# Fused attention and two MLPs on one core: P times V of a head pair issued in four pieces in place of seven

### What does this kernel compute?

```python
scores = scale * np.matmul(q, k.transpose(0, 1, 3, 2))
thresh = np.max(scores, axis=-1, keepdims=True) - tau
scores = np.where(scores >= thresh, scores, -1000000000.0)
scores = scores - np.max(scores, axis=-1, keepdims=True)
attn = np.exp(scores)
attn = attn / (np.sum(attn, axis=-1, keepdims=True) + 1e-09)
attn_out = np.matmul(attn, v)                  # then x = [B*S, H*D]
...
h = x @ w_in;  g = where(h >= 1, h, where(h <= -1, 0, (h + 1) ** 2 / 4));  x = g @ w_out
h = x @ w_in2; g = h - np.tanh(h);                                         out = g @ w_out2
```

### Which lines change?

Only the table that places the key blocks is changed. A key of `PIECE_AT` is the tile number within a pair, its value the row group and the key blocks that are issued there.

```diff
-    PIECE_AT = {1: (0, (0, 1)), 2: (0, (2,)), 3: (0, (3, 4)),
-                5: (1, (0,)), 6: (1, (1,)), 7: (1, (2,)), 8: (1, (3, 4))}
+    PIECE_AT = {1: (0, (0, 1, 2)), 3: (0, (3, 4)), 5: (1, (0, 1)), 7: (1, (2, 3, 4))}
```

### What did one profiled run look like?

How to read it: one execution, slowest core, us unless ns; L and a number is a source line. 1 busy time by engine, 2 the same in 40 slices (tenths; PEclk the granted TensorE clock), 3 DMA queues, 4 the chain that set the end, 5 groups by cost and what they waited for, 6 DMA issues and landing times.

```text
span 1121.7 us, 17096 instructions
## 1 busy us (share of the span) xinstructions
PE 1095.4 (98%) x6128; PEld 927.2 (83%) x6128; DVE 647.5 (58%) x1483; ACT 428.3 (38%) x819; POOL 324.2 (29%) x379
## 2 busy tenths in 40 slices
PE   4999999999999999999999999999999999999998
PEld 4777787778768888888889998988888888899997
DVE  5888888888956554454455578743433433433432
ACT  4888888888834332232233232211111111111111
POOL 4867676767775300000000048440000000000000
PEclk9999999999999999999999999999999999999999
DMA  6443434243234000000000013110010010010101
GB/s 133 98 102 65 97 76 85 65 96 84 52 94 150 1 1 1 1 1 1 1 1 1 1 51 119 57 39 0 1 38 1 1 38 1 1 38 1 29 1 29
DMA packets 92705, 46.18 MB, mean 41 GB/s; under 512 B 58832, under 2 KB 84432, under 8 KB 92624
## 3 DMA queue, kind: packets, MB, share of 16 engines
q1 hardware_dynamic: 92624, 45.10, 16.3%
HBM read 30.93 MB, written 4.72 MB: 32 GB/s over the span
## 4 chain that ended last, share of the span: by engine, by line
PE 90%; DVE 6%; ACT 2%; issue 1%; DMA 1%; SPq 0%; ACTq 0%; DVEq 0%
PE ps_h L938 33%; PE ps_y L964 33%; PE ps_scores L833 8%; PE ps_o L917 8%; PE ps_pt L847 5%; PE ps_rem L804 3%; DVE neg_max L669 1%; DVE act_out L712 1%; DVE g_lo L725 1%; PE ps_rem L852 1%; DVE g_hi L722 1%; ACT mid L562 1%; DVE mid L709 1%; DMA k_stack<-k_stack 0%; ACT q_stack L506 0%
## 5 line engine op out<-in xcount | busy, mean ns | idle before, releaser
L938 PE MATMUL ps_h<-x_halves,w_late 128*128 128x512 f32 (+1 forms) x1440 | 316.0, 368 | 0.0
L938 PEld LDWEIGHTS ps_h<-x_halves,w_late 128*128 128x128 f32 x1440 | 263.7, 188 | 36.2
L565 ACT ACTIVATE act_out<-ps_h 128x512 f32<-128x512 f32 (+1 forms) x80 | 44.5, 556 | 330.8 <-PE ps_h L938 327.6
L964 PE MATMUL ps_y<-g_hi,w_late 128*128 128x512 f32 (+1 forms) x480 | 146.7, 368 | 2.9 <-DVE g_lo L725 2.9
L964 PE MATMUL ps_y<-w_late,g_hi 128*128 128x512 f32 x432 | 142.2, 390 | 0.0
L716 DVE TENSOR_TENSOR act_out<-ps_h,act_out 128x512 f32<-128x512 f32 (+1 forms) x80 | 51.0, 638 | 145.8 <-ACT act_out L565 145.8
L669 DVE TENSOR_REDUCE neg_max<-ps_scores 128x1 f32<-128x576 f32 x144 | 103.3, 753 | 44.2 <-PE ps_scores L833 43.7
L722 DVE CAST g_hi<-act_out 128x512 fp32r<-128x512 f32 (+1 forms) x160 | 74.5, 466 | 90.4 <-PE ps_y L964 87.1
L382 POOL TENSOR_SCALAR prob<-prob,row_inv 128x576 f32<-128x576 f32 x144 | 106.2, 749 | 69.9 <-DVE row_inv L701 66.7
L725 DVE TENSOR_TENSOR g_lo<-act_out,g_hi 128x512 fp32r<-128x512 f32 (+1 forms) x160 | 120.6, 754 | 5.5
L515 ACT ACTIVATE expd<-ps_scores,neg_max 128x576 f32<-128x576 f32 x144 | 102.1, 742 | 45.5 <-DVE neg_max L669 45.5
(11 more groups left out here) (88 smaller groups left out, 1612.8 us busy)
## 6 DMA issues: line engine op xcount, KB each, us to landing
k_stack<-k_stack SPq DMA_DIRECT2D x32, 288.0 KB, 4.0
w_raw<-in_moe_w_in_dram SPq DMA_DIRECT2D x24, 256.0 KB, 2.8
w_raw<-in_moe_w_out_dram SPq DMA_DIRECT2D x24, 256.0 KB, 3.0
out_dram<-xy SPq DMA_DIRECT2D x18, 256.0 KB, 3.0
qk_raw<-in_q_dram SPq DMA_DIRECT2D x15, 288.0 KB, 4.1
qk_raw<-in_k_dram SPq DMA_DIRECT2D x15, 288.0 KB, 4.7
v_keys<-in_v_dram SPq DMA_DIRECT2D x32, 128.0 KB, 2.2
w_raw_late<-in_moe_w_in_dram SPq DMA_DIRECT2D x8, 256.0 KB, 5.3
```

Source lines behind the costliest of these rows:

```text
L938: last = nc.tensor.matmul(ps_h[:, c % 2, 0:width], w_in_block(w, c, kt), x_halves[:, x, kt, 0:width], start=kt == 0 and (w, x) == (0, 0), ...
L964: last = nc.tensor.matmul(o, stays, moves, start=c == 0 and (w, g) == (0, 0), stop=c == NC - 1 and (w, g) == (1, 0))
```

### How fast was the old version?

| | |
|---|---|
| time, median of 3 runs | 1124.94 us (1123.64 to 1124.95) |
| profiled execution: its time, its span | 1123.62 us, 1121.7 us |
| TensorE matmuls busy in the span | 1095.4 us (98%) |
| 60 to 200 us (attention): TensorE, VectorE, ScalarE busy of 140 us | 139.02, 121.66 (409 instructions), 117.30 |
| granted TensorE clock, all stretches | 1.00 |

### Faster or slower?

The edit hardly moved the run time (+0.25%).

| | before | after |
|---|---|---|
| time, median of 15 runs each | 1124.99 us (1123.64 to 1125.7) | 1127.84 us (1126.59 to 1128.6) |
| ratio, 95% interval | | 1.0025 [1.0017, 1.0033] |
| profiled execution, span | 1121.7 us | 1125.8 us |

What follows compares the result with a forecast made beforehand. TensorE was taken to set the pace, busy 139 of 140 us in the attention. Seven times 1.05 us of waits less 0.44 us saved gave about +4.2 us: 1129.1 us, range 1125.8 to 1131.2.

Steps and rivals of the forecast that it cites:

- The place: Every second pair, recurring every 37.2 us: steps (4,5) and (6,7) each gain a key block, step (8,0) loses two.
- The rival: From the experiments: fewer, larger pieces cost by themselves, about +1.4 us for one piece of three key blocks; no chance given.
- a wait of 0.9 us: Step (8,0): TensorE stands about 0.9 us before the scores of tile 1, until the mask of tile 8 ends.
- 0.15 more: Before tile 2: TensorE stands some 0.15 us more, as that tile's mask takes longer than the scores in front.
- The empty step: Step (8,0) lasts 4.42 us; without its 1.30 us of P times V, TensorE has 3.1 us of work.
- The mask: Step (8,0): VectorE's mask of tile 8 takes 0.82 us and ends near 4.0 us into the step.
- That 0.2: VectorE's chain in step (8,0): two thresholds and signals, estimated at 0.2 us.
- The 0.24 us wait for ScalarE: Step (4,5): TensorE's wait of 0.24 us goes, with more P times V in front.
- Merging five pieces into four: P times V: opening a piece costs up to 0.4 us, of which 0.2 is taken as saved.
- The sum: Whole kernel: seven times (1.05 - 0.44), about +4.2 us.
- The drain: The one recurrence after the scores, filled with MLP matmuls: hardly changes.
- The strongest way to the other side: Step (8,0): VectorE's maximum begins earlier, so only savings remain, 7 x 0.44, 1121.9 us; faster was given 0.08.

### Why was the prediction right, and which of its terms were off?

The main cause of the 2.85 us: the new places take both key blocks of P times V out of the step that holds tile 8 and the next pair's tile 0. TensorE, which sets the pace, had work for 4.42 us in that step, called step (8,0) below. Now it is done after 3.25 us and then waits 0.80 us for VectorE's mask of tile 8, since the next scores need one of the two score buffers that exist. The trace after has eight such waits, 6.6 us in all, where the one before has one of 0.8 us.

- **The place.** The prediction held that the order of instructions changes only in every second pair, and that the loss lies in step (8,0). With the new places for the first row group alone the kernel took 1125.07 us (before, in the same rounds: 1124.88), with periods as long as before; for the second group alone, which empties step (8,0), it took 1127.74 us, the whole loss.
- **The mechanism.** With one of the two key blocks left in the step the kernel took 1124.17 us, and the repeating wait was gone. With all of the change, and VectorE's two maxima of that step taken over half of the keys, the wait fell from 0.80 to 0.45 us and the time to 1125.11 us; the same halved maxima in the kernel before moved it to 1124.62 us, no difference beyond the noise. So the wait for VectorE's chain, not the size of the pieces, makes the loss. The rival was that larger pieces cost by themselves. But the pieces of the change cost nothing that shows once VectorE is quicker, and with the first row group alone, which has one of the two pieces of three blocks, the period stays at 37.21 us.
- **The wait, sized.** Forecast were a wait of 0.9 us in front of the next scores, those of tile 1, and 0.15 more before those of tile 2; measured were 0.80, and 0.15 in the score records behind the wait (1.45 for 1.30 us). The empty step was put at 3.1 us of TensorE work and has 3.25. The mask was put at 4.0 us into the step, and the scores right behind it; the mask ended at 3.9 and the scores began at 4.05. That this came out so near is in part luck, since errors in the chain offset each other: the maximum began 1.44 us into the step and not 1.53, and the two took 1.34 us up to the thresholds and not 1.43, while the two thresholds took 0.30 and the scores began 0.15 behind the mask, where 0.2 stood for both. That 0.2 rested on an average of 0.06 us for VectorE's small operations, which the listing of its lines in that stretch doesn't bear out: a threshold alone takes 0.21 us.
- **The savings, sized.** The 0.24 us wait for ScalarE in the step with tiles 4 and 5 went, as forecast. Merging five pieces into four was put at 0.2 us and saved 0.22: the records of P times V in one pair add up to 5.96 us before (1.08, 1.52, 0.76, 1.30, 1.30) and 5.74 after (1.52, 1.08, 1.30, 1.84).
- **The terms that were off.** The sum was 4.2 us, 0.6 for each of seven periods of two pairs; measured was 0.49 a period, 37.21 to 37.71 us (0.80 and 0.15 lost, 0.24 and 0.22 saved). So the wait was put 0.1 us too long. In the last step (8,0) it is 1.05 us, 0.25 more. Together this makes the 3.7 us that the traces show from the first step (8,0) to the last scores (275.17 us before, 278.86 after).
- **The term that was put at nothing.** The drain is the stretch behind the last scores, where the rest of P times V stands between MLP matmuls. It was said to hardly change, but it gave some of the loss back: from the last pair of score tiles to the hidden matmuls behind the first projections it takes 30.99 us before (306.34 to 337.33) and 30.53 after (310.88 to 341.41), with four pieces in place of five. The gain goes with the second row group: with its new places alone the stretch takes 30.55 us, with those of the first alone 31.25. The kernel before with the halved maxima took 31.32 there, so the gain may be as large as 0.8 us; why these differ from 30.99 is not shown. With 0.8 given back, 2.9 of the 3.7 us are left, near the measured 2.85.
- **The strongest way to the other side** was that VectorE's chain would end by the time TensorE runs dry. It didn't, and the kernel before had already shown it: its first step (8,0), at 31 us, has no P times V yet and holds a wait of 0.79 us for the mask. Had the prediction read that row, it need not have added up the chain from single durations.

The spans of the two profiled executions differ by 4.1 us, more than the medians, because the profiled execution before took 1123.62 us, 1.37 less than the median of its kernel, and the one after 1127.83, almost its median. Of the 4.1 us, 0.85 lie ahead of the changed pieces: the first step (8,0) starts at 31.17 us before and 32.02 after, because one group of scores ran slowly at the start of the latter and not of the former (last section). That part belongs to the execution, not to the change: the kernel before with the halved maxima has the same instructions up to there and started that step at 32.09 us. Without it 3.2 us are left.

The Trainium skill (Perfetto Trace Analysis, section "Optimization Strategy") says that a gap which repeats on the engine that should be saturated can mean that there is not enough SBUF or PSUM for the next tile to be allocated, by the number of buffers or the size of the tiles. The trace agrees as far as it goes: the 0.80 us gap comes back every 37.7 us, in front of scores that wait for one of two buffers. More score buffers weren't tried; one key block put back in front of the wait, 0.77 us of matmuls, closed the repeating gap without them.

### What carries over to other kernels?

When the engine that sets the pace also needs another engine's chain to end once per step, work that seems free to move can be filler for that chain: here a step of 4.42 us hid a chain of 4.05, and taking 1.3 us out of it uncovered 0.8. Before such work is moved, set each step's own work against the chain that must end within it, not the average over steps. Look for a step at the kernel's start or end where that work is missing anyway: here it showed the price in the profile before the change.

### What did the runs show of the hardware?

At the start the same matmuls run slowly for a while, and for how long differs between executions. In the kernel before, the third group of scores took 1.31 us, as other groups of eight records do later (1.31 and 1.30 us from 163 to 188 us; TensorE's timeline):

```profile
23.54 1.31 PE L833 MATMUL ps_scores<-k_stack,q_stack 128*128 128x288 f32 x8
```

In the profiled execution of the kernel after it still took 2.27, and the turning behind it 1.76 in place of 1.04:

```profile
23.55 2.27 PE L832 MATMUL ps_scores<-k_stack,q_stack 128*128 128x288 f32 x8
25.62 0.68 PE L803 MATMUL ps_rem<-ident,qk_halves 96*128 96x96 f32 x3
26.09 1.76 PE L846 MATMUL ps_pt<-ident,prob 128*128 128x128 f32 x8
```

In both, the instructions up to there are the same, and TensorE had been idle for 1.45 us shortly before this group. The kernel before with the halved maxima, whose instructions there are also the same, took 2.27 us for the group too, so that it doesn't come from the change. The granted clock reads 1.00, the level of 2.4 GHz, in both stretches, so that the profile's clock column doesn't show what the durations do, and the cause of the slow group stays open. The Trainium skill (TensorE: Matmul & The Clock Gate, section "What's actually happening") says that the number of slow matmuls at a kernel's start varies from run to run; the durations agree with that, 2.27 and 1.31 us for the same group. A pair of single profiles can be off by such an amount, here 0.85 us, nearly a third of the measured change: the medians carry the result.
